# A third-order refinement of the triangular inverse, and a new table of where each step of a stage stands

**Profile.** The page is one execution under the profiler, slowest core; times in us unless marked ns, Lnnn a source line. Parts: engine busy times, 40 slices in busy tenths (PEclk is TensorE's granted clock), DMA queues, the critical chain, the costliest instruction groups (busy, mean ns, idle before and its releaser), DMA issues.

```text
span 1230.1 us, 49348 instructions
## 1 busy us (share of the span) xinstructions
PE 1161.3 (94%) x22128; PEld 1075.9 (87%) x22128; DVE 550.8 (45%) x962; ACT 563.1 (46%) x1348; POOL 460.6 (37%) x535
## 2 busy tenths in 40 slices
PE   4767999999999999999999999999999999999998
PEld 3667889989988989988989999999998898999887
DVE  5655534634634544543543463463453453442120
ACT  2653365355346345435436426535534534543415
POOL 6661154045036126215216305404603612611607
PEclk9988999999999999999999999999999999999999
DMA  6543132133122223222222213213213222311202
GB/s 200 160 115 95 46 99 83 44 99 96 45 83 69 69 80 86 71 78 72 86 67 78 84 34 109 85 45 97 84 50 89 67 73 75 92 28 31 81 17 65
DMA packets 99712, 96.08 MB, mean 78 GB/s; under 512 B 50992, under 2 KB 82480, under 8 KB 99248
## 3 DMA queue, kind: packets, MB, share of 16 engines
q1 hardware_dynamic: 99504, 92.94, 26.4%
HBM read 85.03 MB, written 3.93 MB: 72 GB/s over the span
## 4 chain that ended last, share of the span: by engine, by line
PE 87%; DVE 6%; ACT 3%; issue 2%; POOL 2%; DMA 0%; POOLq 0%; ACTq 0%; DVEq 0%
PE bank L584 33%; PE bank L461 20%; PE bank L625 12%; PE bank L607 8%; PE bank L478 3%; PE bank L485 3%; PE bank L501 2%; PE bank L530 2%; PE bank L491 2%; DVE t_b L793 2%; PE bank L558 1%; POOL wl L448 1%; DVE t_b L785 1%; POOL gl L442 1%; DVE ak L773 1%
## 5 line engine op out<-in xcount | busy, mean ns | idle before, releaser
L442 POOL TENSOR_TENSOR gl<-room,gh 128x256 fp32r<-128x256 f32 x192 | 148.8, 777 | 257.7 <-ACT room L722 257.0
L793 DVE TENSOR_TENSOR t_b<-bank,level 128x512 bf16<-128x512 f32 x120 | 82.5, 688 | 259.4 <-PE bank L461 259.4
L448 POOL TENSOR_TENSOR wl<-room,wh 128x320 fp32r<-128x320 f32 x192 | 169.5, 883 | 29.8 <-ACT wh L646 27.9
L646 ACT ACTIVATE x_b<-bank 128x512 bf16<-128x512 f32 x120 | 71.2, 593 | 151.8 <-PE bank L461 151.2
L430 POOL TENSOR_TENSOR nf<-nf,eye 128x512 f32<-128x512 f32 x24 | 30.8, 1284 | 272.4 <-ACT n_b L646 272.3
L625 PE MATMUL bank<-wh,gh 128*128 128x320 f32 x384 | 120.7, 314 | 9.8 <-POOL wl L448 9.5
L584 PE MATMUL bank<-x_hi,w_hi 128*128 128x256 f32 x648 | 119.7, 293 | 6.1 <-issue 5.1
L584 PE MATMUL bank<-x_hi,w_in_hi 128*128 128x256 f32 x576 | 117.7, 312 | 4.8 <-ACT room L722 3.9
L625 PE MATMUL bank<-wh,gl 128*128 128x320 f32 x384 | 118.3, 308 | 0.0
L625 PE MATMUL bank<-wl,gh 128*128 128x320 f32 x384 | 118.2, 308 | 0.0
L646 ACT ACTIVATE wh<-room 128x320 fp32r<-128x320 f32 x192 | 90.1, 470 | 58.2 <-PE bank L625 45.2
(11 more groups left out here) (113 smaller groups left out, 2455.6 us busy)
## 6 DMA issues: line engine op xcount, KB each, us to landing
room<-wo SPq DMA_DIRECT2D x192, 160.0 KB, 2.3
st<-bk SPq DMA_DIRECT2D x24, 512.0 KB, 4.0
dec<-wdec SPq DMA_DIRECT2D x24, 260.0 KB, 3.1
ak<-a_in SPq DMA_DIRECT2D x48, 128.0 KB, 4.0
r<-rv_in SPq DMA_DIRECT2D x24, 256.0 KB, 3.1
v<-rv_in SPq DMA_DIRECT2D x24, 256.0 KB, 2.9
tv<-vt_in SPq DMA_DIRECT2D x48, 80.0 KB, 2.7
vu<-vt_in SPq DMA_DIRECT2D x48, 80.0 KB, 2.7
```

Of the source, the lines that this page charges most:

```text
L442: pool.tensor_tensor(gl[:, n % M2 % GT, :], gr[:, n % GR, :], gh[:, n % M2 % GT, :], ALU.subtract).then_inc(gl_ok, 1)
L448: pool.tensor_tensor(wl[:, n % WS, :], wr[:, n % WR, :], wh[:, n % WS, :], ALU.subtract).then_inc(wl_ok, 1)
L646: return nc.scalar.activation(o, i, ACT.Copy, scale=scale)
L793: nc.vector.tensor_tensor(t_b[:, :, :], pt(P_T), wide(level_mask[x]), ALU.mult).then_inc(e_t, 1)
```

**Starting point.**

| what | value |
|---|---|
| time, median of three runs | 1229.24 us |
| the profiled execution: own time, span | 1232.17 us, 1230.1 us |
| granted TensorE clock, mean | 0.992 |
| busy TensorE, VectorE, ScalarE, GpSimd | 94%, 45%, 46%, 37% |
| busy TensorE from 200 to 1000 us, per 200 us | 196.36, 195.96, 197.02, 197.12 us |
| VectorE eviction of 128 x 512 to `t_b`, mean | 688 ns |
| GpSimd `k` or `b` scaling; `gl`; `wl`, mean | 1581; 777; 883 ns |

**Reference program.**

```python
for t in range(S):                      # S = 768, state is (B, H, 40, 40)
    y[:, :, t] = np.einsum('bhd,bhde->bhe', rt, state)
    Sa = np.einsum('bhde,bhe->bhd', state, at)
    state = state * wt[:, :, None, :] - np.einsum('bhd,bhe->bhde', Sa, bt)
    state = state + np.einsum('bhd,bhe->bhde', vt, kt)
...
h = np.maximum(np.maximum(x @ w1, x @ w2), x @ w3)      # x: 3072 x 320, w1..w3: 320 x 768
x = h @ w_out                                           # 768 x 320
...
h = x @ w_in                                            # 320 x 2048
g = h * np.tanh(np.log1p(np.exp(h)))                    # written with a guard for large h
out = g @ w_out2                                        # 2048 x 320
```

**Change tried.** One refinement takes the place of two. X0 is turned from its transpose by `x0`; the residual `r` is evicted twice (bf16 in `t_b`, fp32 in `rf`), GpSimd subtracts the two into a low part `rl_b`, `yt` multiplies residual and transpose, and `c` adds three bf16 products to a fresh copy of X0. The last level does not accumulate into X. The transposed accumulations `gt` (`T0` to `T3`) stand in the slot after their level, with `t_b` in two buffers. `y` is split into `y1` and `y2`; the evictions of `ak`, `rv`, `ru` and `y` have entries of their own (`ae`, `ve`, `re`, `ye`); all entries have new places.

```diff
@@ -28,8 +28,7 @@
 TT = NT // PB
 LEVELS = (2, 4, 8, 16, 32)
 NL = len(LEVELS)
-NN = 2
-NX = 1 + NL + NN
+NX = NL + 2
 LAG = 2
 GT = 3
 GR = 2
@@ -80,7 +79,10 @@
         r = [sb(f"r{q}", [PB, NPP, C]) for q in range(2)]
         nf = sb("nf", [PB, NPP, C])
         xf = sb("xf", [PB, NPP, C])
-        n_b, x_b, xt_b, t_b = (sb(n, [PB, NPP, C], BF16) for n in ("n_b", "x_b", "xt_b", "t_b"))
+        n_b, x_b, xt_b = (sb(n, [PB, NPP, C], BF16) for n in ("n_b", "x_b", "xt_b"))
+        t_b = [sb(f"t_b{q}", [PB, NPP, C], BF16) for q in range(2)]
+
+        rf, rl_b, yt_b = xf, x_b, n_b
         zt, ut, s0 = (sb(n, [PB, NPP, C]) for n in ("zt", "ut", "s0"))
         ys = ut
 
@@ -131,6 +133,7 @@
         one_ok, suf_ok, rc_ok, cum_ok, a_scaled, scaled = (sem(n) for n in ("one_ok", "suf_ok", "rc_ok", "cum_ok", "a_scaled", "scaled"))
         p_n, e_n, n_ok, pair_ok, x0_ok, a_ok = (sem(n) for n in ("p_n", "e_n", "n_ok", "pair_ok", "x0_ok", "a_ok"))
         p_t, e_t, p_x, e_x, p_xt, e_xt, p_r, e_r = (sem(n) for n in ("p_t", "e_t", "p_x", "e_x", "p_xt", "e_xt", "p_r", "e_r"))
+        rf_ok, rl_ok, p_yt, e_yt = (sem(n) for n in ("rf_ok", "rl_ok", "p_yt", "e_yt"))
         p_ak, e_ak, p_rv, e_rv, p_bt, e_bt, p_kt, e_kt = (sem(n) for n in ("p_ak", "e_ak", "p_rv", "e_rv", "p_bt", "e_bt", "p_kt", "e_kt"))
         p_z, e_z, p_u, e_u, p_s, e_s, t0_ok, p_s0, e_s0 = (sem(n) for n in ("p_z", "e_z", "p_u", "e_u", "p_s", "e_s", "t0_ok", "p_s0", "e_s0"))
         p_ru, e_ru, p_y, e_y, scat = (sem(n) for n in ("p_ru", "e_ru", "p_y", "e_y", "scat"))
@@ -145,13 +148,17 @@
         PREP = [("n", 0), ("seed", 0)]
         for k in range(NL):
             PREP += [("t", k), ("g", k)]
-        for k in range(NN):
-            PREP += [("r", k), ("c", k)]
-
-
-
-        SLOT = ("z P", "u", "P", "s", "sum ru", "P", "y", "decay S0 P O0", "s0", "S1 S2 P O1", "ak", "S3 P O2", "rv", "S4 P", "bt kt P", "")
-        CHAIN, NEXT = ("z", "u", "s", "sum", "ru", "y", "decay"), ("s0", "ak", "rv", "bt", "kt")
+
+        PREP = PREP + [("x0", 0), ("r", 0), ("yt", 0), ("c", 0)]
+
+
+
+
+
+        SLOT = ("z P", "u", "P s", "sum ru", "T0 y1 re", "P", "T1 rv", "y2 ye P O0", "T2 ak ve", "ae decay P O1",
+                "T3 s0", "S0 S2 P O2", "bt kt", "S1 S3 P", "S4 P", "")
+        CHAIN, NEXT = ("z", "u", "s", "sum", "ru", "re", "y1", "y2", "ye", "decay"), ("s0", "ak", "ae", "rv", "ve", "bt", "kt")
+        TURN = ("T0", "T1", "T2", "T3", "T4")
         SCALE, SCATTER = ("S0", "S1", "S2", "S3", "S4"), ("O0", "O1", "O2")
         FILLED = [i for i, steps in enumerate(SLOT) if "P" in steps.split()]
 
@@ -211,6 +218,8 @@
                 for step in SLOT[i].split():
                     if step in NEXT and step != "s0":
                         run(step, 0, 0)
+                    if step in TURN:
+                        run("gt", 0, TURN.index(step))
                     if step in SCALE:
                         run("scale", 1, SCALE.index(step))
                 if (-1, i) in CUT_AT:
@@ -229,6 +238,8 @@
                             run("wipe", g, 0)
                         if step in NEXT and g + 1 < NS and not (step == "s0" and last(g)):
                             run(step, g + 1, 0)
+                        if step in TURN and g + 1 < NS:
+                            run("gt", g + 1, TURN.index(step))
                         if step in SCATTER:
                             run("scatter", g, SCATTER.index(step))
                         if step in SCALE and g + 2 < NS:
@@ -428,6 +439,9 @@
                 if kind == "n":
                     pool.wait_ge(n_ok, g + 1)
                     pool.tensor_tensor(nf[:, :, :], nf[:, :, :], wide(eye), ALU.add).then_inc(a_ok, 1)
+                if kind == "r":
+                    pool.wait_ge(rf_ok, g + 1)
+                    pool.tensor_tensor(rl_b[:, :, :], rf[:, :, :], t_b[NL % 2][:, :, :], ALU.subtract).then_inc(rl_ok, 1)
                 if kind == "cut":
                     i, k, at = PIECES[x]
                     name = STAGED[i][0]
@@ -496,14 +510,14 @@
                 if kind == "n":
                     pe.wait_ge(a_scaled, g + 1)
                     pe.wait_ge(scaled, 2 * g + 1)
-                    pe.wait_ge(e_r, NN * g)
+                    pe.wait_ge(rf_ok, g)
                     for pp, h in STRAIGHT:
                         final = nc.tensor.matmul(pt(P_T)[HALF[h], pp, :], a_of(g, pp, h), st[g % 2][HALF[h], 0, pp, :], start=True, stop=True)
                     final.then_inc(p_n, 1)
                 if kind == "seed":
                     pe.wait_ge(x0_ok, g + 1)
                     pe.wait_ge(e_x, NX * g)
-                    pe.wait_ge(e_xt, NL * g)
+                    pe.wait_ge(e_yt, g)
                     tiles(P_X, xt_b, eyes(eye_b), start="first").then_inc(p_x, 1)
                     tiles(P_XT, eyes(eye_b), xt_b, start="first")
                 if kind == "t":
@@ -513,16 +527,26 @@
                 if kind == "g":
                     pe.wait_ge(e_t, NL * g + k + 1)
                     pe.wait_ge(e_xt, NL * g + k)
-                    tiles(P_X, xt_b, t_b, start="none").then_inc(p_x, 1)
-                    tiles(P_XT, t_b, xt_b, start="none").then_inc(p_xt, 1)
+                    if k < NL - 1:
+                        tiles(P_X, xt_b, t_b[k % 2], start="none").then_inc(p_x, 1)
+                if kind == "gt" or (kind, k) == ("g", NL - 1):
+                    tiles(P_XT, t_b[k % 2], xt_b, start="none").then_inc(p_xt, 1)
+                if kind == "x0":
+                    pe.wait_ge(e_xt, NL * (g + 1))
+                    tiles(P_X, xt_b, eyes(eye_b), start="first").then_inc(p_x, 1)
                 if kind == "r":
                     pe.wait_ge(a_ok, g + 1)
-                    pe.wait_ge(e_x, NX * g + 1 + NL + k)
+                    pe.wait_ge(e_x, NX * g + NL + 1)
                     tiles(P_T, nf, xf).then_inc(p_r, 1)
+                if kind == "yt":
+                    pe.wait_ge(e_r, g + 1)
+                    tiles(P_XT, t_b[NL % 2], xt_b).then_inc(p_yt, 1)
                 if kind == "c":
-                    pe.wait_ge(e_r, NN * g + k + 1)
-                    pe.wait_ge(e_xt, NL * (g + 1))
-                    tiles(P_X, xt_b, t_b, start="none").then_inc(p_x, 1)
+                    pe.wait_ge(rl_ok, g + 1)
+                    pe.wait_ge(e_yt, g + 1)
+                    tiles(P_X, xt_b, t_b[NL % 2], start="none")
+                    tiles(P_X, xt_b, rl_b, start="none")
+                    tiles(P_X, yt_b, t_b[NL % 2], start="none").then_inc(p_x, 1)
                 if kind == "ak":
                     pe.wait_ge(scaled, 2 * g + 2)
                     pe.wait_ge(e_y, g)
@@ -532,16 +556,18 @@
                 if kind == "rv":
                     pe.wait_ge(v_landed, 16 * (g + 1))
                     pe.wait_ge(r_landed[g % 2], 16 * (g // 2 + 1))
-                    pe.wait_ge(e_s0, ends(g))
+                    pe.wait_ge(e_ru, g)
                     tiles(P_C, v, r[g % 2]).then_inc(p_rv, 1)
                 if kind == "bt":
                     pe.wait_ge(e_ak, g + 1)
                     turned(P_D, st[g % 2][:, 0, :, :]).then_inc(p_bt, 1)
                 if kind == "kt":
                     pe.wait_ge(e_rv, g + 1)
+                    pe.wait_ge(e_s0, ends(g))
                     turned(P_C, st[g % 2][:, 1, :, :]).then_inc(p_kt, 1)
                 if kind == "s0":
                     pe.wait_ge(t0_ok, g)
+                    pe.wait_ge(e_rv, g + 1)
                     for pp, h in STRAIGHT:
                         final = nc.tensor.matmul(pt(P_C)[USED[h], pp, 0:D], tv[HALF[h], h, pp, 0:D], eye[HALF[h], 0:D], start=True, stop=True)
                     final.then_inc(p_s0, 1)
@@ -569,12 +595,13 @@
                 if kind == "ru":
                     pe.wait_ge(e_u, 2 * g + 2)
                     crossed(P_C, ut, r[g % 2], C).then_inc(p_ru, 1)
-                if kind == "y":
+                if kind == "y1" and not first(g):
+                    pe.wait_ge(e_s, ends(g + 1))
+                    pe.wait_ge(e_s0, ends(g))
+                    tiles(P_D, s0, r[g % 2], start="first", passes_on=True)
+                if kind == "y2":
                     pe.wait_ge(e_s, ends(g + 1))
                     pe.wait_ge(e_rv, g + 1)
-                    if not first(g):
-                        pe.wait_ge(e_s0, ends(g))
-                        tiles(P_D, s0, r[g % 2], start="first", passes_on=True)
                     pe.wait_ge(e_ru, g + 1)
                     stacked(P_D, rvu, C, start="first" if first(g) else "none").then_inc(p_y, 1)
 
@@ -629,9 +656,9 @@
             def run(kind, g, x):
                 if kind == "ready":
                     pe.wait_ge(s_const, NC_FIRST)
-                if kind in ("n", "seed", "t", "g", "r", "c", "ak", "rv", "bt", "kt", "s0"):
+                if kind in ("n", "seed", "t", "g", "gt", "x0", "r", "yt", "c", "ak", "rv", "bt", "kt", "s0"):
                     prepare(kind, g, x)
```

(36 more changed lines are left out.)

**Effect.** Run time went up by 3.7%.

The change makes the kernel slower: 1276.16 us median (1271.62 to 1280.15) against 1230.03 us before (four runs each), a ratio of 1.0373 (95% interval 1.0346 to 1.0401).

The account below looks back on a forecast made before the run. TensorE, about 98% busy from 200 us on, was taken to bound the kernel. Issue time -11, order -4, eviction waits -2 and GpSimd wait +8 summed to -9 us: 1219 us, range 1201 to 1237.

Parts of the forecast that it names:

- The start I take as unchanged within 3 us: At the kernel's start, bound by latency and weight loading, the time was to stay the same within 3 us.
- 0.5 to 1 us of wait in the dozen stages with up and down portions: TensorE waiting for GpSimd's `wl`, ready after 7.1 us but wanted after about 6.3 us: +8 us in all.
- -0.45 us a stage: TensorE's issue time: one fp32 residual goes (-0.98 us), bf16 groups go from 19 to 21 (+0.54 us); -11 us in all.
- -0.18 us a stage: TensorE's order: nine runs of 128-row work in a stage instead of ten, about 0.09 us per step each way; -4 us.
- short eviction waits: On TensorE, turned accumulations as filler before the next accumulation shrink these waits, worth 1 to 3 us, summed as -2 us.
- The rival: GpSimd enters the subtraction's slot late behind the `b` scaling; 12 stages each lose 2.5 us: about 1242 us; slower given 0.16.

**Why the prediction was wrong.**

The prediction was 1219 us, faster; the measured time is 1276.2 us, 3.7% slower. **The main cause is the new table of places, not the new refinement.** With the new refinement under the table of before the kernel took 1225.4 us (ratio 0.9964, 0.9952 to 0.9976); with the two old refinements under the new table 1251.2 us (1.0153, 1.0115 to 1.0192). The table does its damage in two ways. By itself it lengthens the start by about 20 us: `n`, the product with which the preparation of a stage begins, starts for stage 3 at 97.3 us before and at 117.4 us with the table alone. And together with the new refinement it costs about 30 us in the 20 stretches from there to `n` of stage 23 that neither half has alone (+22.0 us, where the refinement alone brings -9.7 and the table alone +1.8). Of these 30 us 16.8 go when the refinement's subtraction alone is moved from GpSimd to VectorE. The rest was not separated in full: with the subtraction moved TensorE still waits 15.6 us for GpSimd's `wl`, against 7.0 us under the old table.

**"The start I take as unchanged within 3 us": the step that failed first.** With both halves `n` of stage 3 starts 24.5 us later. Until then no portion runs, so a stage lasts as long as its chain of product, eviction and next product, and every place in the table counts, also on engines that are half idle. The sum of the prediction was made in the stages in which portions hide all that. How the 24.5 us divide, by kernels that undo one thing after the other: 3.2 us go when VectorE's scans and its scaling of `a`, of which the new table puts the second scan and the scaling behind the residual and directly in front of the next `n`, stand earlier; 3.6 more when GpSimd's `k` scaling also goes in front of the new subtraction (who subtracts hardly matters here: 0.2 us); 4.8 more when the turned copies `bt` and `kt` go out of the way of the residual and the scan out of the way of the last eviction; 7.0 more with the whole old table; and 5.8 us are the new refinement's own chain. What holds the 7.0 us was not separated by a run; the trace shows three other operations, 4 us of VectorE, between the evictions of the fourth and the fifth level, where 1.6 us stood before, and in the second stage the fifth eviction began 1.8 us after its product was done. The granted clock belongs to this loss: between 70 and 100 us it is 0.89 before and 0.64 after, and TensorE did 540 products there instead of 686. How much of the 24.5 us is that clock was not measured by itself.

**"0.5 to 1 us of wait in the dozen stages with up and down portions": the right place, mis-sized.** In these stages, the long stretches of about 52 us, TensorE waits 2.0 us there for `wl`, the low part that GpSimd splits off. The prediction had 7.1 us from the residual's start to the end of that `wl`, and TensorE's need of it after 6.3 us. Measured are 8.5 us (614.90 to 623.37) and 6.6 us. The need was right. GpSimd's work was too short by 1.4 us: 0.2 up to the end of the subtraction, 0.5 in the `k` scaling, 0.7 in `gl` and `wl`. Those three lengthen beside VectorE's operations: the `k` scaling takes 2.13 us beside a scan, 1.22 us on average before, and `gl` and `wl` behind it 1.17 and 1.30 us instead of 0.78 and 0.88. The Trainium skill, SBUF — State Buffer, section "SBUF: two separate sides", says that VectorE and GpSimd share a pair of ports as an exclusive lock, also against a VectorE operation with two inputs in SBUF where the GpSimd operation reads SBUF, so that the later one stands still until the earlier one's instruction is done. This trace agrees: the scan started at 617.80 during the subtraction and took 2.19 us (1.24 us for a scan of the same shape at 66.88, where GpSimd was idle), and the `k` scaling ended 1.0 us after the scan.

**The wait also costs clock, which the sum had no term for.** Behind the 2 us of idle time the granted clock fell from 1.00 to 0.84 and 0.59 in the next two 3 us stretches (the lower level is 1.2 GHz, half of 2.4), and from 624.04 to 627.55 twelve products went by in 3.5 us that take 1.8 us at 0.15 us each. This came behind the wait in eight of the ten long stretches. But most of these 1.7 us are not the clock's own price. In the two other stretches the clock stayed at 1.00, and there TensorE waited twice more for GpSimd, which was still late; one of them, TensorE's waits from 773.33 to 827.92 us:

```profile
PE bank L652 <- POOL wl L462: 2.8, 3, 2.0
```

With the new refinement under the old table a long stretch takes 52.02 us and has one wait of 0.7 us for `wl`. Against the same stretches of that kernel, the eight with the lower clock are 3.0 us longer on average and the two without it 2.4 us. So GpSimd's lateness costs about 2.4 us a stretch, and the clock about 0.6 us, an estimate from these ten. The Trainium skill, TensorE: Matmul & The Clock Gate, section "HAM oscillation — how this bites in real kernels", describes waits that return each time and let each next piece of work start at the lower clock. The waits of its example are longer, about 3 to 5 us; here it is seen with a wait of 2.0 us, and in eight stretches of ten.

That this collision is most of what the steady stages lose is shown from both sides. With the subtraction moved to VectorE and the table kept, the 20 stretches took 988.9 us instead of 1005.7; with the subtraction kept on GpSimd, and the `k` scaling and VectorE's scans moved in front of it, a long stretch took 52.62 us instead of 55.02. Each half alone is harmless there: 974.0 us with the refinement alone, 985.6 us with the table alone, 983.8 us before.

**What held.** "-0.45 us a stage" of issue time, one fp32 group of 0.98 us against two bf16 groups of 0.27 us, is right: with the old table the 20 stretches lose 9.7 us, 0.49 us each. "-0.18 us a stage" for one run of 128-row work less was too much: the table alone takes 0.1 us from a short stretch and nothing from a long one. The 2 us for "short eviction waits" did not come: the waits on `t_b` did fall, from 4.1 to 1.7 us, but waits on the turned copy `xt_b` (3.0 us) took their place.

**The rival.** "2.5 us in each of 12 stages, about 1242 us" was close for the steady part (2.5 us on average in ten stretches), but by luck: it had GpSimd enter that slot late because of the `b` scaling, and GpSimd was done with that at 611.72 and stood idle for 2.64 us in front of the subtraction. It also began from the same start, and so still lacked the 24.5 us that make half of the difference.

**What to carry to other kernels.**

Before a table of places is judged by its steady stages, walk it once with nothing to hide behind, over the first stages, where each place on a queue can be latency. A helper engine that is 40% busy can still hold up the tightest one if an instruction in its in-order queue waits for a late input: put what does not depend on that input in front of it. When two changes come together, run each with the other undone: here one half was faster, and its gain was lost in the other.

**What the runs showed of the hardware.**

GpSimd and VectorE operations on SBUF lengthened each other by about their overlap: in the stage shown, the scan overlapped the subtraction by 1.1 us and took 0.95 us longer, and the `k` scaling overlapped the scan by 1.1 us and took 0.9 us longer. By the groups of instructions of the two traces, the second scan took 2148 ns on average after (1523 before), the `k` scaling 2099 ns (1220 before), and the scaling of `a` 1148 ns (753 before), with shapes and operations unchanged; the `k` scaling was back at 1210 ns with the subtraction on VectorE, when GpSimd no longer reached it at the time of the scan. A single wait of 2.0 us, in a TensorE that had been busy up to it, was followed by the lower clock in eight of ten stretches, so it can be enough. In the seven kernels of the experiments, where the waits for `wl` were at most 1.0 us, it came in one of seventy long stretches, behind two such waits of 1.0 and 0.6 us.
